# Two feed-forward layers behind a short convolution: the tiles that TensorE reads are moved to whole 128-byte lines

## The chip, the cores and the metric

The kernel runs on one core of a Trainium2 chip. The metric is the device time of one execution in microseconds (us), the median of the timed runs. The engines are TensorE (PE; its weight loads are PEld), VectorE (DVE), ScalarE (ACT), GpSimd (POOL) and the DMA engines, whose transfers are issued here by SyncE (SP) and, twice, by ScalarE. The core's own memory has 128 partitions; a tile lies at the same byte offset in each of them. That offset is what this change is about.

## The reference

A causal convolution over seven positions, with softmax weights for each of eight heads, then two feed-forward layers without residuals:

```python
w = exp(weight - max(weight)); w = w / (sum(w) + 1e-09)          # 8 x 7
x = einsum('hk,bskhg->bshg', w, windows of 7 positions of x)     # x: 4 x 4096 x 192
h = x @ moe_w_in;   g = max(h, 0)**2;       x = g @ moe_w_out    # 192 -> 2048 -> 192
h = x @ moe2_w_in;  g = max(0.01 * h, h);   x = g @ moe2_w_out
```

All of it is float32.

## The kernel before

The 16384 rows are cut into 32 tiles of 512. A tile goes through layer A (squared ReLU) and layer B (leaky ReLU); one layer of one tile is a phase, and the phases run A0, A1, then B and A in turn in a loop of 30 turns (lines 375 to 378), then B, B. The data is kept transposed: 128 + 64 features on the partitions, the 512 rows along them.

Each float32 operand is split into a rounded part (hi) and what is left (lo), and a product is made of three: hi x hi, lo x hi, hi x lo. Matmuls come in pairs: `both` (line 254) issues one on the lower 64 rows of the array (line 256) and one on the upper 64 (line 257), which run side by side into two banks, each with its own load of weights. `up` (line 269) makes two chunks of 128 of the 2048 hidden features out of `inp`, in 9 pairs; `down` (line 330) adds the same two chunks to the output, in 10 pairs, out of `g_hi` and `g_lo`. A phase has 8 steps p, each an `up` two steps ahead and a `down`. ScalarE empties the `up` banks into `act` (line 405) and rounds `g` to `g_hi` (line 413); VectorE makes `g` from `act` (692, 694) and `g_lo` (699), and does the convolution taps for the next tile (655) between them. At the end of a phase `leave_psum`, `turn_rest` and `add_rest` bring the output together in `rest_low`, `sum_low`, `rest_both`, `rest_swapped`, `y`, `y_rest`; those of layer A become the `inp` of layer B, those of B are stored (221, 223). SyncE's queue loads `x_raw`, `x_raw_rest` and the weights through `stage_in` and `stage_out`, copies halves of `inp` across (203) and stores the output.

The lead-in: PE multiplies `zeros` six times, then `first_rest` (317) makes the first tile's convolution of the last 64 features with the weights `diag` on `x_raw_first`, then five more products on `zeros`, then `up_first` (289), 18 pairs. At the same time VectorE runs seven taps into `conv` and ScalarE splits it into `inp` (489).

In every matmul the weights are `win_hi`, `win_lo`, `wout` (or `diag`, `zeros`), the moving operand of 512 columns is `inp`, `g_hi` or `g_lo` (or `x_raw_first`, `zeros`).

The tiles are declared at lines 68 to 110. They lie in the memory in that order, each from the next multiple of 32 bytes on.

Of the kernel before, what the change touches and what calls it, by code (L numbers as in the profile page):

```python
# [28 lines left out]
P = 128  # L29
UNIT = P // 2  # L30
UNITS = 3
TILE = 512
HALF = TILE // 2
# [9 lines left out]
def build(nc, x, x_first, x_rest, taps, w_in, w_out, out):  # L43

    tiles, _, width = x.shape
    TAPS = taps.shape[2]
    TAP_PAIRS = (TAPS + 1) // 2
# [8 lines left out]
    with ExitStack() as ctx:  # L56
        def sb(name, shape, dt=F32):
            return ctx.enter_context(nc.sbuf_tensor(name, shape, dt))

        def psum(name):  # L60
            return ctx.enter_context(nc.psum_tensor(name, [P, TILE], F32))
# [12 lines left out]
        stage_out = [sb(f"stage_out{s}", [P, QC, D]) for s in range(2)]  # L74

        zeros = sb("zeros", [P, TILE], F32R)
        tap_zero = sb("tap_zero", [P, 1])
        tap_unused = sb("tap_unused", [P, 1])

        tap_raw = sb("tap_raw", [P, 3, TAPS])  # L80
        tap_neg = sb("tap_neg", [P, 3])
        tap_exp = sb("tap_exp", [P, 3, TAPS])
        tap_sum = sb("tap_sum", [P, 3])
        tap_den = sb("tap_den", [P, 2])
        tap_inv = sb("tap_inv", [P, 2])
        tap_w = sb("tap_w", [P, 2, TAPS])
        ident = sb("ident", [P, 2, UNIT])
        diag = sb("diag", [P, TAP_PAIRS, P])
        x_raw_first = sb("x_raw_first", [P, width])
        x_raw = sb("x_raw", [P, width])  # L90
        x_raw_rest = sb("x_raw_rest", [P, TAPS - 1 + HALF])
        conv = sb("conv", [P, TILE])
        conv_rest = sb("conv_rest", [P, HALF])

        inp = [sb(f"inp{i}", [P, 2, UNITS, TILE], F32R) for i in range(2)]

# [8 lines left out]
        rest_swapped = sb("rest_swapped", [P, TILE])  # L108
        y = [sb(f"y{m}", [P, TILE]) for m in (A, B)]
        y_rest = [sb(f"y_rest{m}", [P, TILE]) for m in (A, B)]  # L110

        h_ps = [psum(f"h_ps{i}") for i in range(RING)]
        y_ps = [psum(f"y_ps{k}") for k in range(2)]
# [731 lines left out]
```

## Time and profile before

| | |
|---|---|
| timed runs | 2289.66, 2292.45, 2292.8 us; median 2292.45 |
| the profiled execution | 2290.16 us, of which its span is 2287.9 |
| PE busy | 2278.4 us, 19486 matmuls |
| PE weight loads | 1891.6 us |
| VectorE busy | 1807.4 us |
| ScalarE busy | 1454.9 us |
| HBM | 19.21 MB read, 12.58 MB written |

Busy is the time in which at least one instruction of an engine runs. Matmuls overlap one another, so a busy PE can still be fed faster or slower; what tells its speed is the distance from the start of one pair to the start of the next. The span goes from the first to the last instruction of the program; an execution is somewhat longer than its span.

### The profile page before, as it was taken

The page shows a single profiled execution, that of the slowest core. Times are in us where ns is not written, and L with a number is a line of the kernel's source. Part 1 is how long each engine was busy: PE and PEld are TensorE (multiplying, and loading weights), DVE is VectorE, ACT ScalarE, POOL GpSimd, SP SyncE. Part 2 cuts the span into 40 slices and gives each one's busy share as a digit, 9 for nine tenths or more (in the row PEclk, how much of TensorE's full clock was granted, in tenths as well). Part 3 has the DMA queues.
Part 4 walks back from the last instruction along what each step waited for, and adds up shares of the span by engine and source line. Part 5 has one row for each costly group of instructions (what it writes and reads, how often), then busy time and mean ns, then how long its engine had stood idle before and what let it go on. Part 6 is the DMA issues. An engine that isn't in the chain of part 4 may idle for free.

```text
span 2287.9 us, 52806 instructions
## 1 busy us (share of the span) xinstructions
PE 2278.4 (100%) x19486; PEld 1891.6 (83%) x19486; DVE 1807.4 (79%) x2923; ACT 1454.9 (64%) x2565; POOL 1.7 (0%) x9
## 2 busy tenths in 40 slices
PE   9999999999999999999999999999999999999999
PEld 7888888888888888888888888888888888888887
DVE  8977888778887778877788777887778877788876
ACT  7766666666666666666666666666666666666665
POOL 0000000000000000000000000000000000000000
PEclk9999999999999999999999999999999999999999
DMA  3101101011000110001100011011010010110100
GB/s 121 47 24 32 32 14 28 23 32 32 16 25 23 32 32 16 25 23 32 32 16 25 23 32 32 16 26 32 23 32 22 24 28 23 32 32 14 28 16 24
DMA packets 37157, 65.39 MB, mean 29 GB/s; under 512 B 4496, under 2 KB 8464, under 8 KB 37136
## 3 DMA queue, kind: packets, MB, share of 16 engines
q1 hardware_dynamic: 36848, 64.83, 10.6%
q8 instruction: 14, 0.23, 0.0%
q10 hardware_dynamic: 288, 0.28, 0.0%
q14 instruction: 7, 0.06, 0.0%
HBM read 19.21 MB, written 12.58 MB: 14 GB/s over the span
## 4 chain that ended last, share of the span: by engine, by line
PE 99%; ACT 0%; DMA 0%; DVE 0%; ACTq 0%; issue 0%
PE h_ps L256 45%; PE y_ps L256 30%; PE rest_ps L256 20%; PE h_ps L257 2%; PE y_ps L257 1%; PE rest_ps L257 1%; DMA x_raw_first<-x_first 0%; PE rest_ps L322 0%; ACT act L405 0%; ACT rest_low L453 0%; DVE rest_both L708 0%; DVE y_rest L722 0%; ACTq L56 0%; ACT rest_swapped L464 0%; ACT sum_low L457 0%
## 5 line engine op out<-in xcount | busy, mean ns | idle before, releaser
L256 PE MATMUL h_ps<-inp,win_hi 64*128 64x512 f32 x3072 | 1040.4, 392 | 1.0 <-ACT act L405 1.0
L257 PE MATMUL h_ps<-inp,win_hi 64*128 64x512 f32 x3072 | 1040.4, 392 | 0.0
L413 ACT ACTIVATE g_hi<-g 128x512 fp32r<-128x512 f32 x1024 | 636.0, 632 | 337.2 <-DVE g L694 165.2
L405 ACT ACTIVATE act<-h_ps 128x512 f32<-128x512 f32 x1024 | 554.8, 594 | 404.0 <-PE h_ps L257 396.4
L256 PE MATMUL y_ps<-g_hi,wout 64*128 64x512 f32 x2048 | 802.1, 392 | 0.0
L257 PE MATMUL y_ps<-g_hi,wout 64*128 64x512 f32 x2048 | 802.0, 392 | 0.0
L699 DVE TENSOR_TENSOR g_lo<-g,g_hi 128x512 fp32r<-128x512 f32 x1024 | 688.1, 690 | 133.3 <-ACT g_hi L413 92.0
L256 PEld LDWEIGHTS h_ps<-inp,win_hi 64*128 64x128 f32 x3072 | 564.3, 184 | 121.9 <-issue 1.5
L256 PE MATMUL h_ps<-inp,win_lo 64*128 64x512 f32 x1536 | 601.2, 392 | 0.0
L257 PE MATMUL h_ps<-inp,win_lo 64*128 64x512 f32 x1536 | 601.2, 392 | 0.0
L257 PEld LDWEIGHTS h_ps<-inp,win_hi 64*128 64x128 f32 x3072 | 564.3, 184 | 0.2
L692 DVE TENSOR_TENSOR g<-act 128x512 f32<-128x512 f32 x504 | 326.1, 688 | 181.8 <-ACT act L405 177.4
L256 PEld LDWEIGHTS y_ps<-g_hi,wout 64*128 64x128 f32 x2048 | 376.3, 184 | 80.6 <-DVE y L715 0.2
L256 PE MATMUL rest_ps<-g_hi,wout 64*128 64x512 f32 x1024 | 401.1, 392 | 0.6 <-ACT g_hi L413 0.6
L257 PE MATMUL rest_ps<-g_hi,wout 64*128 64x512 f32 x1024 | 401.1, 392 | 0.0
L256 PE MATMUL rest_ps<-g_lo,wout 64*128 64x512 f32 x1024 | 401.0, 392 | 0.0
L257 PE MATMUL rest_ps<-g_lo,wout 64*128 64x512 f32 x1024 | 401.0, 392 | 0.0
L257 PE MATMUL y_ps<-g_lo,wout 64*128 64x512 f32 x1024 | 401.0, 392 | 0.0
L256 PE MATMUL y_ps<-g_lo,wout 64*128 64x512 f32 x1024 | 401.0, 392 | 0.0
L694 DVE SCALAR_TENSOR_TENSOR g<-act 128x512 f32<-128x512 f32 x512 | 329.8, 684 | 68.6 <-ACT act L405 67.5
L257 PEld LDWEIGHTS y_ps<-g_hi,wout 64*128 64x128 f32 x2048 | 376.3, 184 | 0.0
L256 PEld LDWEIGHTS h_ps<-inp,win_lo 64*128 64x128 f32 x1536 | 282.2, 184 | 60.2 <-DVE win_lo L601 0.2
(64 smaller groups left out, 2248.7 us busy)
## 6 DMA issues: line engine op xcount, KB each, us to landing
inp<-inp SPq DMA_DIRECT2D x126, 256.0 KB, 3.8
x_raw<-x_tiles SPq DMA_DIRECT2D x32, 259.0 KB, 3.2
out_tiles<-y SPq DMA_DIRECT2D x32, 256.0 KB, 2.0
out_tiles<-y_rest SPq DMA_DIRECT2D x32, 128.0 KB, 2.3
x_raw_rest<-x_rest SPq DMA_DIRECT2D x31, 131.0 KB, 3.0
stage_in<-w_in_a SPq DMA_DIRECT2D x4, 384.0 KB, 4.0
stage_out<-w_out_a SPq DMA_DIRECT2D x4, 384.0 KB, 4.2
stage_in<-w_in_b SPq DMA_DIRECT2D x4, 384.0 KB, 4.1
```

Source lines behind the costliest of these rows:

```text
L256: nc.tensor.matmul(banks[0][:, :], left[0], right[0], start=start, stop=stop)
L257: return nc.tensor.matmul(banks[1][:, :], left[1], right[1], start=start, stop=stop)
L405: nc.scalar.activation(act[:, c % ACT_RING, :], h_ps[c % RING][:, :], ACT.Relu if m == A else ACT.Copy).then_inc(h_emptied, 1)
L413: nc.scalar.activation(g_hi[:, c % RING, :], g[:, c % RING, :], ACT.Copy).then_inc(g_hi_ready, 1)
L692: nc.vector.tensor_tensor(out_g, a, a, ALU.mult).then_inc(g_ready, 1)
L694: nc.vector.scalar_tensor_tensor(out_g, a, 0.01, a, ALU.mult, ALU.max).then_inc(g_ready, 1)
L699: nc.vector.tensor_tensor(g_lo[:, c % RING, :], g[:, c % RING, :], g_hi[:, c % RING, :].bitcast(F32), ALU.subtract).then_inc(g_lo_ready, 1)
```

## The change

The declarations change their order, nothing else: `ident` moves up behind `zeros`; then come `inp`, `act`, `g`, `g_hi`, `g_lo`, the sums and `y`, `y_rest`, `conv` and `conv_rest`; and behind them the small tiles of the lead-in: the taps, `diag`, `x_raw_first`, `x_raw`, `x_raw_rest`. No instruction, wait or transfer changes. The start of `inp` goes from byte 140448 to byte 129664 of each partition.

```diff
         zeros = sb("zeros", [P, TILE], F32R)
+        ident = sb("ident", [P, 2, UNIT])
+
+        inp = [sb(f"inp{i}", [P, 2, UNITS, TILE], F32R) for i in range(2)]
+
+        act = sb("act", [P, ACT_RING, TILE])
+        g = sb("g", [P, RING, TILE])
+        g_hi = sb("g_hi", [P, RING, TILE], F32R)
+        g_lo = sb("g_lo", [P, RING, TILE], F32R)
+
+        sum_low = sb("sum_low", [P, TILE])
+        rest_low = sb("rest_low", [P, TILE])
+        rest_both = sb("rest_both", [P, TILE])
+        rest_swapped = sb("rest_swapped", [P, TILE])
+        y = [sb(f"y{m}", [P, TILE]) for m in (A, B)]
+        y_rest = [sb(f"y_rest{m}", [P, TILE]) for m in (A, B)]
+
+        conv = sb("conv", [P, TILE])
+        conv_rest = sb("conv_rest", [P, HALF])
         tap_zero = sb("tap_zero", [P, 1])
         tap_unused = sb("tap_unused", [P, 1])
 
...
         tap_w = sb("tap_w", [P, 2, TAPS])
-        ident = sb("ident", [P, 2, UNIT])
         diag = sb("diag", [P, TAP_PAIRS, P])
         x_raw_first = sb("x_raw_first", [P, width])
         x_raw = sb("x_raw", [P, width])
         x_raw_rest = sb("x_raw_rest", [P, TAPS - 1 + HALF])
-        conv = sb("conv", [P, TILE])
-        conv_rest = sb("conv_rest", [P, HALF])
-
-
-
-
-        inp = [sb(f"inp{i}", [P, 2, UNITS, TILE], F32R) for i in range(2)]
-
-        act = sb("act", [P, ACT_RING, TILE])
...
```

## Rows read from the trace of the kernel before

**Rows 1.** The page, parts 1 and 2: busy time, granted clock by slice.
```profile
PE 2278.4 (100%) x19486; PEld 1891.6 (83%) x19486; DVE 1807.4 (79%) x2923; ACT 1454.9 (64%) x2565; POOL 1.7 (0%) x9
...
PEclk9999999999999999999999999999999999999999
```
**Rows 2.** The page, part 4: the chain that ended last, by engine.
```profile
PE 99%; ACT 0%; DMA 0%; DVE 0%; ACTq 0%; issue 0%
```
**Rows 3.** All waits of PE: us in total, times, longest.
```profile
PE y_ps L256 <- POOL zeros L569: 1.3, 1, 1.3
PE rest_ps L322 <- DMA x_raw_first<-x_first: 1.1, 1, 1.1
PE h_ps L256 <- ACT act L405: 1.0, 1, 1.0
PE rest_ps L256 <- ACT g_hi L413: 0.6, 1, 0.6
```
**Rows 4.** Timeline in the loop, first and last of 14 pairs: start, us.
```profile
999.75 0.39 PE L256 MATMUL rest_ps<-g_hi,wout 64*128 64x512 f32 x1
...
1002.79 0.39 PE L256 MATMUL h_ps<-inp,win_hi 64*128 64x512 f32 x1
```
**Rows 5.** Timeline of PE: the 19th pair and the last of the kernel.
```profile
15.71 0.47 PE L256 MATMUL h_ps<-inp,win_hi 64*128 64x512 f32 x1 [1.04 <-ACT act L405]
...
2282.15 0.39 PE L256 MATMUL y_ps<-g_hi,wout 64*128 64x512 f32 x1
```
**Rows 6.** Groups by line and shape: busy us, mean ns, then idle before.
```profile
L322 PE MATMUL rest_ps<-x_raw_first,diag 128*128 128x512 f32 x8 | 3.7, 605 | 1.1 <-DMA x_raw_first<-x_first 1.1
```
**Rows 7.** Timeline of PE in the lead-in: products on zeros, then on inp.
```profile
1.92 0.62 PE L256 MATMUL y_ps<-zeros 64*128 64x512 f32 x1
...
3.62 0.62 PE L256 MATMUL y_ps<-zeros 64*128 64x512 f32 x1
...
9.36 0.39 PE L256 MATMUL y_ps<-zeros 64*128 64x512 f32 x1
...
10.29 0.40 PE L256 MATMUL h_ps<-inp,win_hi 64*128 64x512 f32 x1
10.53 0.39 PE L256 MATMUL h_ps<-inp,win_hi 64*128 64x512 f32 x1
...
14.04 0.39 PE L256 MATMUL h_ps<-inp,win_hi 64*128 64x512 f32 x1
14.27 0.39 PE L256 MATMUL h_ps<-inp,win_hi 64*128 64x512 f32 x1
```
**Rows 8.** Stretches: us, busy us of PE, PEld, DVE, ACT, POOL; clock, DMA, GB/s.
```profile
10.50:14.20 3.70, 3.70 (x34) 2.83 (x32) 2.71 (x5) 3.17 (x5) 0.00 (x0) 1.00 0.85 207
95.00:166.10 71.10, 71.10 (x614) 59.03 (x612) 56.41 (x92) 45.05 (x80) 0.00 (x0) 1.00 0.10 27
1000.00:1600.00 600.00, 600.00 (x5146) 498.23 (x5144) 477.61 (x776) 379.43 (x669) 0.00 (x0) 1.00 0.09 25
```
**Rows 9.** Groups by line and shape on VectorE and ScalarE.
```profile
L699 DVE TENSOR_TENSOR g_lo<-g,g_hi 128x512 fp32r<-128x512 f32 x1024 | 688.1, 690 | 133.3 <-ACT g_hi L413 92.0
L413 ACT ACTIVATE g_hi<-g 128x512 fp32r<-128x512 f32 x1024 | 636.0, 632 | 337.2 <-DVE g L694 165.2 <-PE y_ps L257 102.1 <-DVE g L692 67.1
L397 ACT ACTIVATE wout<-stage_out 128x768 fp32r<-128x768 f32 x8 | 6.7, 837 | 0.0
L625 DVE TENSOR_TENSOR wout<-stage_out,wout 128x512 fp32r<-128x512 f32 x8 | 5.5, 684 | 0.0
```
**Rows 10.** Timeline in the lead-in: the last tap and the first split.
```profile
8.53 0.75 DVE L655 SCALAR_TENSOR_TENSOR conv<-x_raw,tap_exp,conv 128x512 f32<-128x512 f32 x1
...
9.32 0.72 ACT L489 ACTIVATE inp<-conv,tap_inv 128x512 fp32r<-128x512 f32 x1 [1.62 <-DVE conv L655]
```
**Rows 11.** The chain in order of time: start, us, what.
```profile
1.19 4.16 DMA x_raw_first<-x_first
...
2284.53 0.69 DVE y_rest L722
```
**Rows 12.** The page, part 6: transfers, KB each, us to landing.
```profile
out_tiles<-y SPq DMA_DIRECT2D x32, 256.0 KB, 2.0
out_tiles<-y_rest SPq DMA_DIRECT2D x32, 128.0 KB, 2.3
```

More of the change, by code:

```diff
@@ L76, in build @@
         zeros = sb("zeros", [P, TILE], F32R)
[L77 to L86, printed above, removed]
-        ident = sb("ident", [P, 2, UNIT])
[L88 to L91, printed above, removed]
-        conv = sb("conv", [P, TILE])
-        conv_rest = sb("conv_rest", [P, HALF])
+        ident = sb("ident", [P, 2, UNIT])
         inp = [sb(f"inp{i}", [P, 2, UNITS, TILE], F32R) for i in range(2)]
@@ L110, in build @@
         y_rest = [sb(f"y_rest{m}", [P, TILE]) for m in (A, B)]
+        conv = sb("conv", [P, TILE])
+        conv_rest = sb("conv_rest", [P, HALF])
+        tap_zero = sb("tap_zero", [P, 1])
+        tap_unused = sb("tap_unused", [P, 1])
+        tap_raw = sb("tap_raw", [P, 3, TAPS])
+        tap_neg = sb("tap_neg", [P, 3])
+        tap_exp = sb("tap_exp", [P, 3, TAPS])
+        tap_sum = sb("tap_sum", [P, 3])
+        tap_den = sb("tap_den", [P, 2])
+        tap_inv = sb("tap_inv", [P, 2])
+        tap_w = sb("tap_w", [P, 2, TAPS])
+        diag = sb("diag", [P, TAP_PAIRS, P])
+        x_raw_first = sb("x_raw_first", [P, width])
+        x_raw = sb("x_raw", [P, width])
+        x_raw_rest = sb("x_raw_rest", [P, TAPS - 1 + HALF])
         h_ps = [psum(f"h_ps{i}") for i in range(RING)]
```

## The prediction

> **What bounds the kernel now.** I read the page of the profile first. TensorE (PE) is busy for 2278.4 of 2287.9 us, in every one of the forty slices, at the full granted clock [rows 1]. The chain of work that ended last is PE for 99% [rows 2]. The list of waits says how much of PE's time is anybody else's: four waits, of 1.3, 1.1, 1.0 and 0.6 us, 4.0 us together, each of them once [rows 3]. So the time is the number of pairs multiplied by the spacing of pairs, with a lead-in and a tail.
>
> The number comes from the code: `up` issues 9 pairs for each of 8 p, `down` 10 pairs for each of 8 p (two chunks of five), so 19 x 8 = 152 pairs a phase, and 32 tiles x 2 layers = 64 phases: 9728 pairs, 19456 matmuls. The page's 19486 are these, 22 on `zeros` (11 pairs in the code) and 8 on `x_raw_first` [rows 1, 6].
>
> The spacing comes from the timeline of PE. From the pair at 999.75 to the one at 1002.79 us there are 13 spacings, 3.04 / 13 = 0.2338 us, rows being rounded to 0.01 [rows 4]. Over the long stretch it is finer: `up_first` has 18 pairs (10.29 to 14.27), the 19th starts at 15.71 and the last at 2282.15. That is 2266.44 us for 9709 spacings, 0.2334 each, with the wait of 0.6 us in it [rows 3, 5, 7]. Both kinds of moving operand, `g_hi` and `g_lo` (five pairs) and `inp` (nine), stand in the 14 rows of [rows 4], so they share one spacing.
>
> Check of the sum against the profiled execution: 10.29 to the first real pair + 17 spacings to 14.27 + 1.44 to the 19th pair + 2266.44 to the last one + 5.75 from there to the end (2282.15 to 2287.9) = 2287.9 us. The execution that was profiled took 2290.16, so 2.26 lie round its span. The three timed runs were 2289.66, 2292.45 and 2292.8; the four executions of this same program average 2291.3.
>
> **What the change does, with addresses.** No instruction is added, removed or moved; the 52806 of the page stay, in their order, with their waits and queues. Only start addresses differ. Within a partition the tiles lie in the order of their declarations, each starting at the next multiple of 32 bytes. The first stands at 16512 = 8 x 2048 + 128. Up to `zeros` every tile is a multiple of 128 bytes, and `zeros` stands at 127104 (remainder 128 by 2048, 0 by 128). Then before: 448 bytes of small tap tiles, `ident` 512, `diag` 2048, `x_raw_first` 2072, `x_raw` 2072, `x_raw_rest` 1048, `conv` 2048, `conv_rest` 1024, with roundings, and `inp` at 140448: remainder 1184 by 2048, 32 by 128. `inp`, `act`, `g`, `g_hi`, `g_lo`, the sums and `y` are multiples of 2048 from there on, so all have this remainder. After: `zeros` ends at 129152, `ident` takes 512, `inp` starts at 129664, remainder 640 by 2048 and 0 by 128, the others with it. `conv` goes from 32 to 0 by 128. The tap tiles, `diag`, `x_raw_first` and `x_raw` move by 73216 = 143 x 512 bytes and keep every remainder up to 512. So the change does what its words say for `inp`, `g_hi` and `g_lo`; the two other tiles that PE reads, `diag` and `x_raw_first`, stay 64 bytes off a line, and matter for 3.7 us only [rows 6].
>
> **Part 1, the moving reads of PE.** The price of a moved read is bounded by the nearest rows, and they are near: `zeros` stands on whole 128-byte lines, is moving operand and weights in one, has the same shape (64 x 512 against 64 x 128 weights, two halves), and runs at full clock, by its spacing, in the five products that keep PE warm. The last four start from 9.36 on, and the first `inp` pair at 10.29: 0.93 / 4 = 0.2325 us [rows 7]. The `inp` pairs behind it, 32 bytes off a line, run 10.53 to 14.04: 3.51 / 15 = 0.2340 [rows 7]. Rounding of the rows is 0.01 over four spacings, 2.5 ns each, so the two agree. By the rows the price of the alignment lies between -4 ns (0.2300 against 0.2340) and +1 ns (0.2350 against 0.2340) a pair; times 9727 that is -39 to +10 us. I take 0: four rounded starts are too coarse to tell 0.2325 from 0.2334, and the gap is not larger than the rounding. A second row argues the same way: in 10.5 to 14.2 us the DMA engines are 0.85 busy at 207 GB/s, in the loop 0.10 at 27 GB/s, with ScalarE and VectorE writing the tiles that PE reads, and the spacing is 0.233 to 0.234 in both [rows 4, 7, 8]. Nothing that shares the memory with PE shows in the spacing now, so there is nothing of that kind to give back.
>
> The level of the clock says the spacing is more than the bare stream: the first `zeros` pairs, with PE idle before them, start from 1.92 to 3.62 with four spacings, 0.425 each [rows 7]. The granted clock on the page doesn't resolve this stretch, but 512 columns in that time is the 1.2 GHz level. At the 2.4 GHz level a pair that only streamed would take half, 0.213; the pairs take 0.233. These 20 ns are there with `zeros`, on whole lines, too. The Trainium skill ("TensorE: Matmul & The Clock Gate", section "Wait — 56ns, not 53.3ns?") puts back-to-back matmuls of N columns at N / 2.4 GHz and some 2.5 ns, 215.8 ns for 512; if the start address were what keeps this kernel from that, the pairs would lose 17.5 ns each and the sum would be 2291.3 - 9727 x 0.0175 = 2121 us, an estimate from that page. The same skill speaks against this change: "SBUF - State Buffer" (section "Door 1: The DMA port swizzle", its note on cachelines) has lines of 16 bytes; 32 and 0 are both multiples of 16, a row of 2048 bytes is 128 such lines either way, and by that the sum is unchanged. By that rule the trace agrees, as far as 0.2325 and 0.2340 can tell.
>
> **Part 2, ScalarE and VectorE.** Their operands move as well. Rows of one shape on tiles at either remainder: VectorE 128x512, `wout<-stage_out` (both on whole lines) 684 ns, and `g_lo<-g,g_hi` (32 bytes off) 690. ScalarE: `wout<-stage_out` 128x768 on whole lines 837, `g_hi<-g` 128x512 off the line 632, so 256 elements more cost 205 ns, 0.80 ns each, and 512 elements are 410 ns and 222 of fixed cost: no sign of a line in either [rows 9]. VectorE's difference, 6 ns, is the bound I take for one instruction, to either side; the value is 0. In the loop this is hidden under PE: of 71.10 us (one pair of tiles) VectorE is busy 56.41 and ScalarE 45.05, and PE never waits [rows 8]. VectorE would have to take 71.10 / 56.41, 26% longer, to become the bound. If it is faster, PE gains nothing.
>
> **Part 3, lead-in and tail.** The chain there is `x_raw_first`'s transfer (from 1.19, 4.16 us [rows 11]), 3.7 us of `first_rest` [rows 6], five products on `zeros`, then `up_first` without a gap. The address of `x_raw_first` keeps its remainders, so I cost its transfer at nothing. VectorE's seven taps end at 9.28 and ScalarE's first split runs 9.32 to 10.04, 0.25 us ahead of the first real pair at 10.29 [rows 7, 10]. That cover hides what `conv`'s new place costs; beyond it each ns is paid once. The stalls of 1.0 and 0.6 us hang on three or four instructions of ScalarE and VectorE each, 6 ns apiece: under 0.05 us. The tail is five such instructions behind one another (`leave_psum`, `turn_rest`, `add_rest`), of which `y_rest` takes 0.69, again under 0.05 us, and a store that lands in 2.3 us [rows 11, 12]. Its 2048-byte rows leave from a new address; the nearest transfers are the other store, 2.0 us, and the load of `x_raw_first`, 4.16, so -0.3 to +1.9 us; I take 0. Transfers inside `inp` are hidden: PE waits for none of them [rows 3].
>
> **Sum.** 2287.9 + 0 + 0 + 0 = 2287.9 us of span, 2290.16 with what lies round it. I forecast the timed runs at the average of the four executions, 2291.3 us, with bounds of the small terms -0.4 and +2.0 us, and with 1.6 us to either side for the spread of executions (2289.66 to 2292.8).
>
> **The rivals.** (A) Faster: a read that starts off a 128-byte line touches 17 lines instead of 16, and each costs PE a share. Price: 1/17 of 0.2333 us = 13.7 ns, times 9727 = 133 us, so 2158 us; and if all that lies above the bare stream goes, 20 ns, 195 us, 2097 us. For it: the 20 ns are not explained by anything in the profile. Against: `zeros` on whole lines shows them as well [rows 7]. What survives of it is a partial gain of 0.5 to 4 ns, 5 to 39 us, 2252 to 2286 us. The clock could not give it back: it is granted in full already. Chance 0.09 for all of it.
>
> (B) Slower: after the change the moving rows begin on the same kind of boundary as the weights in `win_hi`, `win_lo` and `wout`, which stand on whole lines before and after, and each pair loads two sets of weights while it streams. If the two reads met in one memory bank, every pair would pay. One tick of the 1.2 GHz level is 0.83 ns, so 8 us, 2299 us; it decides the sign from 0.47 ns a pair (4.6 us / 9727). For it: nothing stands at remainder 640 in the trace. Against: the `zeros` products take weights and moving data from the very same lines and are no slower [rows 7]. Chance 0.06.
>
> (C) The change touches only times that PE's queue covers, or the lead and tail: the forecast, in effect, with up to 2 us either way. That the tiles don't land where they are said to is excluded by the sum of addresses above; it would also give no change.
>
> **How the numbers follow.** What a measurement of this kernel can tell from no change is about 0.2%, 4.6 us. No change within that 0.85, faster 0.09 (A), slower 0.06 (B). The range holds the whole of the first case, 2287.5 to 2297.0 us about the median of before, and leaves 0.15 outside; the unlikely tens of microseconds of A stay out.
>
> **What would show it.** In the profile of the changed kernel: 13 spacings of pairs in the loop again 3.03 to 3.04 us, and 600 us of the loop again holding about 5146 matmuls (A: over 5160 for a 1 ns gain; B: under 5130 for a 0.83 ns loss). Part 2: VectorE's 690 and ScalarE's 632 within 6 ns; PE's waits still four. Part 3: the first `inp` pair at 10.3 us, the last end 5.7 us behind the last pair. The prediction is wrong if the spacing isn't 0.233 to 0.234, which would mean that `zeros`, being all zeros and in a quiet part, was no fair stand-in for `inp`.

## The result, and the profile after

The changed kernel takes 2227.4 us, the median of four runs (2225.68 to 2227.84), against 2292.62 for the kernel before beside it: a ratio of 0.9717, 95% interval 0.9700 to 0.9734. That is 2.8% faster where no change was forecast. The execution that was profiled took 2227.52 us, its span is 2225.5.

The page after, parts 1 and 2, answers to [rows 1]:

```profile
PE 2215.9 (100%) x19486; PEld 2204.9 (99%) x19486; DVE 1802.2 (81%) x2923; ACT 1453.2 (65%) x2565; POOL 1.7 (0%) x9
...
PEclk9999999999999999999999999999999999999999
```

The same instructions, the same clock, PE still always busy, and 62.5 us less of it. The share of busy time is 100% in both and could not have shown this; the spacing of the pairs does. In the loop, on the timeline (start, us, instruction), answering to [rows 4]:

```profile
999.79 0.39 PE L254 MATMUL rest_ps<-g_hi,wout 64*128 64x512 f32 x1
999.84 0.39 PE L255 MATMUL rest_ps<-g_hi,wout 64*128 64x512 f32 x1
...
1002.74 0.39 PE L254 MATMUL h_ps<-inp,win_hi 64*128 64x512 f32 x1
```

13 spacings take 2.95 us, 0.2269 each; before they took 3.04. The stretch views are finer, and the rest of this document reads them (the stretch, its length in us, busy us of PE, PEld, DVE, ACT, POOL, each with the number of instructions, then clock, DMA share and GB/s), answering to [rows 8]:

```profile
95.00:166.10 71.10, 71.10 (x630) 71.10 (x628) 58.26 (x95) 45.76 (x82) 0.00 (x0) 1.00 0.10 27
1000.00:1600.00 600.00, 600.00 (x5297) 600.00 (x5295) 485.58 (x788) 390.26 (x689) 0.00 (x0) 1.00 0.10 28
```

5297 matmuls touch these 600 us where 5146 did. About three of the count are matmuls still running at the left edge, so the spacing of pairs is 1200 / (count - 3): 1200 / 5294 = 0.2267 us after, 1200 / 5143 = 0.2333 before. The bare stream, 512 columns at the 2.4 GHz level, is 0.2133 us; above it lie 13.3 ns a pair in place of 20.0.

The waits of PE are what they were, so nothing was taken off or put on any of them:

```profile
PE y_ps L254 <- POOL zeros L567: 1.3, 1, 1.3
PE rest_ps L320 <- DMA x_raw_first<-x_first: 1.2, 1, 1.2
PE h_ps L254 <- ACT act L403: 1.0, 1, 1.0
PE rest_ps L254 <- ACT g_hi L411: 0.7, 1, 0.7
```

The timeline of the four places that make up the sum, against [rows 5] and [rows 7]:

```profile
12.54 0.39 PE L254 MATMUL h_ps<-inp,win_hi 64*128 64x512 f32 x1
...
16.39 0.39 PE L254 MATMUL h_ps<-inp,win_hi 64*128 64x512 f32 x1
...
17.84 0.46 PE L254 MATMUL h_ps<-inp,win_hi 64*128 64x512 f32 x1 [1.04 <-ACT act L403]
...
2219.71 0.39 PE L254 MATMUL y_ps<-g_hi,wout 64*128 64x512 f32 x1
```

The 9709 spacings from the 19th pair to the last take 2201.87 us, 64.57 less. The lead-in gave back 2.25 us: the first pair on `inp` starts at 12.54, not 10.29, so the changed kernel is later there. The 17 spacings behind it are 0.13 shorter, the stall is 0.01 longer, the tail 0.04. Sum: -64.57 + 2.25 - 0.13 + 0.05 = -62.4 us, the difference of the spans.

The 2.25 us of the lead-in are the clock's. The group of the eight matmuls on `x_raw_first`, 3.7 us in [rows 6], is

```profile
L320 PE MATMUL rest_ps<-x_raw_first,diag 128*128 128x512 f32 x8 | 5.9, 900 | 1.2 <-DMA x_raw_first<-x_first 1.2
```

and their weight loads on the timeline start 0.85 apart up to 9.90 and 0.43 from there on:

```profile
9.05 0.34 PEld L320 LDWEIGHTS rest_ps<-x_raw_first,diag 128*128 128x128 f32 x1 [0.52 <-issue]
9.90 0.19 PEld L320 LDWEIGHTS rest_ps<-x_raw_first,diag 128*128 128x128 f32 x1 [0.52 <-issue]
10.33 0.19 PEld L320 LDWEIGHTS rest_ps<-x_raw_first,diag 128*128 128x128 f32 x1 [0.24 <-issue]
```

The step by a factor of two is the one between the 1.2 and the 2.4 GHz level; each of these plain float32 records takes about as long as two pairs (0.43 us beside 0.23), so 0.43 is the upper level here. PE had been idle since its sixth product on `zeros`. The kernel before, in its profile, was at the upper level there, 0.43 apart, after much the same pause (1.1 us). Other kernels below show the one or the other, with first tiles in the same places, so I don't put it down to the change; it fits the 2 to 3 us by which executions of one kernel differ (2289.66 and 2292.8).

### The profile page after: what moved, and what is told of

It is laid out like the page before. It is cut to its first block, busy times and chain, and to the rows that moved or that the text cites. A ratio compares the mean times of both kernels' runs of the same rounds, so it can differ in the third digit from the quotient of the medians.

```text
span 2225.5 us, 52806 instructions
## 1 busy us (share of the span) xinstructions
PE 2215.9 (100%) x19486; PEld 2204.9 (99%) x19486; DVE 1802.2 (81%) x2923; ACT 1453.2 (65%) x2565; POOL 1.7 (0%) x9
## 4 chain that ended last, share of the span: by engine, by line
PE 99%; ACT 0%; DMA 0%; DVE 0%; ACTq 0%; issue 0%
PE h_ps L254 37%; PE y_ps L254 24%; PE rest_ps L254 16%; PE h_ps L255 10%; PE y_ps L255 7%; PE rest_ps L255 5%; PE rest_ps L320 0%; DMA x_raw_first<-x_first 0%; ACT act L403 0%; ACT rest_low L451 0%; DVE rest_both L706 0%; DVE y_rest L720 0%; ACTq L56 0%; ACT sum_low L455 0%; ACT rest_swapped L462 0%
## 5 line engine op out<-in xcount | busy, mean ns | idle before, releaser
L254 PE MATMUL h_ps<-inp,win_hi 64*128 64x512 f32 x3072 | 1022.1, 386 | 1.0 <-ACT act L403 1.0
L255 PE MATMUL h_ps<-inp,win_hi 64*128 64x512 f32 x3072 | 1022.1, 386 | 0.0
L254 PE MATMUL y_ps<-g_hi,wout 64*128 64x512 f32 x2048 | 790.6, 386 | 0.0
L255 PE MATMUL y_ps<-g_hi,wout 64*128 64x512 f32 x2048 | 790.6, 386 | 0.0
L254 PE MATMUL h_ps<-inp,win_lo 64*128 64x512 f32 x1536 | 592.6, 386 | 0.0
L255 PE MATMUL h_ps<-inp,win_lo 64*128 64x512 f32 x1536 | 592.6, 386 | 0.0
L254 PE MATMUL rest_ps<-g_hi,wout 64*128 64x512 f32 x1024 | 395.3, 386 | 0.7 <-ACT g_hi L411 0.7
L255 PE MATMUL rest_ps<-g_hi,wout 64*128 64x512 f32 x1024 | 395.4, 386 | 0.0
L254 PE MATMUL rest_ps<-g_lo,wout 64*128 64x512 f32 x1024 | 395.3, 386 | 0.0
L255 PE MATMUL y_ps<-g_lo,wout 64*128 64x512 f32 x1024 | 395.3, 386 | 0.0
L255 PE MATMUL rest_ps<-g_lo,wout 64*128 64x512 f32 x1024 | 395.3, 386 | 0.0
L254 PE MATMUL y_ps<-g_lo,wout 64*128 64x512 f32 x1024 | 395.3, 386 | 0.0
```

Of the source, the lines that this page charges most:

```text
L254: nc.tensor.matmul(banks[0][:, :], left[0], right[0], start=start, stop=stop)
L255: return nc.tensor.matmul(banks[1][:, :], left[1], right[1], start=start, stop=stop)
```

## The experiments

The first theories: **L**, a pair costs 0.2267 us when its moving operand starts on a 128-byte line and 0.2333 when it doesn't; **M**, 640 by 2048 is a lucky place; **O**, the order of the small tiles does it. Later came **R**: what counts is the distance from the weights' address to the moving operand's. All weight slices (`win_hi`, `win_lo`, `wout`, in steps of 512 bytes) lie at remainder 128 by 256; below, distance is the remainder by 256 of (start of the moving tile - start of the weights). Before, 1184 - 128 = 1056, which is 32; after, 640 - 128 = 512, which is 0. Unused bytes are put in as

```diff
+        pad = sb("pad", [P, 24])          # 96 bytes, ahead of inp
         inp = [sb(f"inp{i}", [P, 2, UNITS, TILE], F32R) for i in range(2)]
```

and where an edit is told in bytes below, it is this one with another number. Where no interval is given the time is that of one execution, and the 600 us stretch of its profile is what is read. Executions of one program here differ by up to 3.3 us, so differences of that size between single ones aren't read.

**The old order on a line** (order_before_on_line; 96 bytes, as above, in the old order of tiles: `inp` at 1280, distance 128).

> The old order of the tiles with 96 unused bytes ahead of inp: inp, act, g, g_hi, g_lo and the sums start at remainder 0 by 128 (1280 by 2048), conv stays 32 off. Theory L (a pair of matmuls is spaced 0.2267 us when its moving operand starts on a 128-byte line and 0.2333 when it doesn't): 0.2267, about 2227 us. Theory M (the place by 2048 decides, 640 is a lucky one): 0.2333 or a third value, about 2292 us. Theory O (the order of the small tiles or conv does it): 0.2333, 2292 us.

```profile
1000.00:1600.00 600.00, 600.00 (x5168) 488.93 (x5166) 480.00 (x781) 380.86 (x672) 0.00 (x0) 1.00 0.09 25
```

2282.77 us (five runs), ratio 0.9959, interval 0.9945 to 0.9973: a seventh of the gain. 1200 / 5165 = 0.2323 us. Theory L, the idea in the words of the change, falls here: every tile that PE reads in the loop is on a 128-byte line, and 55 us are missing.

**The new order, 32 bytes off a line** (`[P, 8]`; distance 32).

> The new order with 32 unused bytes ahead of inp: everything from inp on is 32 bytes off a line (672 by 2048). Theory L: 0.2333 us a pair, about 2292 us. Theory M: between the two, near 0.2267 since 672 is close to 640. Theory O: 0.2267, about 2227 us.

```profile
1000.00:1600.00 600.00, 600.00 (x5146) 481.22 (x5144) 477.74 (x774) 379.06 (x667) 0.00 (x0) 1.00 0.09 25
```

2291.58 us: the kernel before, with the new order. Theory O is out, M's guess that 672 would be near 640 is too, and 32 bytes undo the whole change.

**64 bytes off** (`[P, 16]`; distance 64).

> The new order with 64 unused bytes ahead of inp: 64 bytes off a 128-byte line, but on a 64-byte line. Theory L as it stands: 0.2333 us a pair, about 2292 us. Theory L with a line of 64 bytes in place of 128: 0.2267, about 2227 us. Theory M leaves it open.

```profile
1000.00:1600.00 600.00, 600.00 (x5246) 489.13 (x5244) 485.19 (x788) 388.40 (x684) 0.00 (x0) 1.00 0.10 26
```

2247.07 us, 1200 / 5243 = 0.2289 us: off the line and faster than the old order on it, and neither of the two values that L allowed.

**Only the tiles of VectorE and ScalarE off.**

```diff
-        act = sb("act", [P, ACT_RING, TILE])
-        g = sb("g", [P, RING, TILE])
         g_hi = sb("g_hi", [P, RING, TILE], F32R)
         g_lo = sb("g_lo", [P, RING, TILE], F32R)
+        pad = sb("pad", [P, 8])
+        act = sb("act", [P, ACT_RING, TILE])
+        g = sb("g", [P, RING, TILE])
```

> The new order with inp, g_hi and g_lo on 128-byte lines, and act, g, the sums, y and conv, which PE never reads, 32 bytes off. Theory L: 0.2267 us a pair, about 2227 us. Theory V (ScalarE's and VectorE's accesses off a line take cycles of the memory from PE): 0.2333, about 2292 us, or between.

2225.84 us, the full gain. What `act`, `g`, the sums, `y` and `conv` stand on plays no part (the small tiles of the lead-in moved along with them); what is left is the tiles that PE itself reads.

**Everything shifted by 32 bytes** (the unused bytes ahead of `win_hi`, the first tile; distance stays 0).

> The new order with 32 unused bytes ahead of the very first tile: weights and moving tiles all shift together (weights 32 off, inp 672 by 2048), their distance stays. Theory R (what counts is the distance between the weights' address and the moving operand's, since both streams are read at once): 0.2267 us a pair, about 2227 us. Theory L2 (what counts is where the moving operand itself starts): as with only the moving tiles at 672, 0.2333 us, about 2292 us.

```profile
1000.00:1600.00 600.00, 600.00 (x5298) 495.89 (x5296) 485.57 (x788) 390.22 (x689) 0.00 (x0) 1.00 0.10 28
```

2227.46 us, the full gain, with `inp` at the very place by 2048 (672) that cost 64 us when the weights stayed behind. This is theory R, and against L and M.

**128, 512 and 640 bytes ahead of inp**: all on 128-byte lines, distances 128, 0 and 128.

> 128 unused bytes ahead of inp: remainder 768 by 2048, 0 by 256, 256 by 512. Moving operands on a 128-byte line. Theory L (128-byte lines alone): 0.2267 us, 2227 us. Theory 256 (a second size, 256 or more, counts as well, as 1280 with its 0.2324 us hints, which is 0 by 256 like this one): 0.2324 us, about 2282 us.

> 512 unused bytes ahead of inp: remainder 1152 by 2048, the same as 640 by 128, 256 and 512, and other by 1024. Theory L and theory 256 (with a second size up to 512): 0.2267 us, 2227 us. If the place by 1024 or 2048 counts: another value, up to 0.2333 us and 2292 us.

> 640 unused bytes ahead of inp: remainder 1280 by 2048, as the old order with 96 bytes had it, with the new order of the small tiles. If the remainder of the moving tiles decides: 0.2324 us, 2282 us, the same as there. If the old order's small tiles or conv (32 off there) cost the difference: 0.2267 us, 2227 us.

2282.25, 2227.66 and 2292.52 us. The first repeats the old order on a line, the second is the full gain. The third has the same distance as the first and takes 10 us more. It also has its moving tiles at the same place by 2048 as the old order on a line, 1280, which took 2282.77, so the place by 2048 doesn't decide between these two either. The timeline shows what it does:

```profile
1000.48 0.39 PE L256 MATMUL rest_ps<-g_hi,wout 64*128 64x512 f32 x1
...
1000.97 0.40 PE L255 MATMUL rest_ps<-g_hi,wout 64*128 64x512 f32 x1
```

The two halves of one pair, issued behind one another, start 0.49 us apart, the second-issued one first; the upper half of the array runs two pairs ahead of the lower and stays there to the end. In the kernel at 128 bytes the halves are side by side:

```profile
999.78 0.39 PE L255 MATMUL h_ps<-inp,win_hi 64*128 64x512 f32 x1
999.79 0.39 PE L256 MATMUL h_ps<-inp,win_hi 64*128 64x512 f32 x1
```

So at distance 128 there are two rhythms, 1200 / (5166 - 3) = 0.2324 and 1200 / (5146 - 3) = 0.2333 us.

**The kernel before, brought to distance 0 with nothing on a line** (before_distance_0).

```diff
+        pad = sb("pad", [P, 8])
         win_hi = [sb(f"win_hi{m}", [P, PAIRS, UNITS, P], F32R) for m in (A, B)]
...
+        pad_back = sb("pad_back", [P, 120])
         inp = [sb(f"inp{i}", [P, 2, UNITS, TILE], F32R) for i in range(2)]
```

> The old order, 32 unused bytes ahead of the first tile and 480 ahead of inp: the weights are 32 off a 128-byte line, inp, g_hi and g_lo stay 32 off as before, and the distance from weights to moving operand goes from 32 to 0 by 512 (it was 544 by 2048 at 1184 - 128... by 512 that is 32). Nothing is on a line. Theory R (distance 0 by 512 is the fast one): 0.2267 us a pair, about 2227 us. Theory L and L2 (the start of the moving operand on a line): 0.2333, about 2292 us.

```profile
1000.00:1600.00 600.00, 600.00 (x5298) 567.59 (x5296) 485.68 (x788) 390.10 (x689) 0.00 (x0) 1.00 0.10 28
```

2226.43 us (four runs), ratio 0.9711, interval 0.9694 to 0.9727. In the old order, with weights and moving tiles all 32 bytes off a line, it is as fast as the changed kernel. The line isn't the cause. (The difference of the starts by 2048 was 1056 before, not the 544 of the expectation; by 512 and by 256 both are 32.)

**The weights alone 32 off** (weights_32_off; `[P, 8]` ahead of `win_hi`, and 2016 bytes ahead of `inp`, so that this keeps 640 by 2048; distance -32, that is 224). `stage_in`, `stage_out`, `zeros` and `ident` lie between the two and move with the weights; PE reads none of them in the loop.

> The new order, weights 32 off a line, inp and the rest at remainder 640 by 2048 as in the changed kernel; distance -32, or 480 by 512. Theory L2 (only the moving operand's start counts): 0.2267 us, 2227 us. Theory R: not 0.2267; if it counts in both directions alike, near 0.2333 and 2292 us, else some value between.

```profile
1000.00:1600.00 600.00, 600.00 (x5146) 483.02 (x5144) 477.71 (x776) 379.62 (x669) 0.00 (x0) 1.00 0.09 25
```

2290.01 us. The moving tiles stand at the remainder that the changed kernel gives them, on their lines, and the whole gain is gone.

**256 and 384 bytes ahead of inp** (distances 0 and 128 by 256; 256 and 384 by 512).

> The new order with 256 unused bytes ahead of inp: distance 256 by 512, on a 128-byte line. Theory R with a period of 256 bytes: 0.2267 us, 2227 us. With a period of 512: another value, 0.232 to 0.233 as at distance 128, 2280 to 2292 us. Theory L says 2227 us.

> The new order with 384 unused bytes ahead of inp: distance 384 (-128) by 512. Theory R with a period of 256: as distance 128, 0.2324 us, 2282 us. With a period of 512: open, 2240 to 2292 us; it is faster than distance 128 only if the sign of the distance counts.

2227.53 and 2291.95 us. The fast value is there at 0, 256 and 512, and not at 128 or 64: as far as these points tell, it comes back every 256 bytes. At 384 the halves again run two pairs apart and the spacing is 0.2333.

**inp alone at distance 32**, all that follows at 0.

```diff
+        pad = sb("pad", [P, 8])
         inp = [sb(f"inp{i}", [P, 2, UNITS, TILE], F32R) for i in range(2)]
...
+        pad_back = sb("pad_back", [P, 504])
         act = sb("act", [P, ACT_RING, TILE])
```

> The new order with inp 32 bytes further (distance 32) and all that follows at distance 0 by 512. Theory R applied to each product by itself: the nine pairs of a step that stream inp are 0.2333 us apart, the ten that stream g_hi or g_lo 0.2267: mean 0.2298, 31 us above the changed kernel, about 2258 us. If a pair's spacing hangs on the tiles of its neighbours, or the whole stream falls into one rhythm: 0.2267 or 0.2333 throughout, 2227 or 2292 us.

```profile
1000.00:1600.00 600.00, 600.00 (x5178) 502.42 (x5176) 482.31 (x784) 382.33 (x674) 0.00 (x0) 1.00 0.10 25
```

2277.47 us, 1200 / 5175 = 0.2319. Neither expectation: more than each product paying for itself (0.2298), less than one rhythm for all. Nine pairs of nineteen at distance 32 cost 0.0052 / 0.0066, four fifths of what all nineteen do.

**448 columns in place of 512**, at distances 0 and 32.

```diff
-                nc.tensor.matmul(banks[0][:, :], left[0], right[0], start=start, stop=stop)
-                return nc.tensor.matmul(banks[1][:, :], left[1], right[1], start=start, stop=stop)
+                n = TILE if start else TILE - 64
+                nc.tensor.matmul(banks[0][:, 0:n], left[0], right[0][:, 0:n], start=start, stop=stop)
+                return nc.tensor.matmul(banks[1][:, 0:n], left[1], right[1][:, 0:n], start=start, stop=stop)
```

> The changed kernel, but all matmuls except the first of each sum stream 448 columns in place of 512, so 64 of the 512 rows of data get only a part of their sums; distance 0. Bare stream 448 / 2.4 GHz = 186.7 ns. If what is above it is fixed per load of weights (13.3 ns at distance 0): 200.0 ns. If it grows with the columns (1/16 of the stream): 198.3 ns. If VectorE becomes the bound, stalls appear between runs of pairs.

> The same with 448 columns (64 rows of data get only a part of their sums) and inp and what follows at distance 32. Fixed cost per load of weights (20 ns at distance 32): 206.7 ns. Growing with the columns (20/213.3 of the stream): 204.2 ns. Theory R asks that it be slower than at distance 0.

The results of both are incomplete in 64 of 512 rows; only the times are read. The same stretch of the two:

```profile
1000.00:1600.00 600.00, 599.13 (x5780) 540.34 (x5778) 521.64 (x860) 419.98 (x751) 0.00 (x0) 1.00 0.11 30
```

```profile
1000.00:1600.00 600.00, 600.00 (x5760) 540.83 (x5758) 520.84 (x859) 420.81 (x751) 0.00 (x0) 1.00 0.11 30
```

2047.4 and 2054.48 us; spacings 0.2077 and 0.2084 us. Of 152 pairs of a phase 10 still stream 512 columns, so the bare stream is (142 x 186.7 + 10 x 213.3) / 152 = 188.4 ns, and 19.3 and 20.0 ns lie above it. But PE is no longer free of stalls, in the kernel at distance 0 least of all. There every second phase has two long spacings, as here, where 0.42 us pass between two pairs that stand behind one another:

```profile
1058.56 0.36 PE L255 MATMUL h_ps<-inp,win_hi 64*128 64x448 f32 x1
...
1058.98 0.47 PE L255 MATMUL h_ps<-inp,win_hi 64*128 64x448 f32 x1
```

By the starts of all pairs in the 600 us, 20 spacings at distance 0 and 18 at distance 32 are over 0.26 us; without them the means are 0.2065 and 0.2079. So distance 0 keeps 0.7 ns of its 6.7 with the stalls and 1.3 without, and has lost most of its advantage either way, while distance 32 costs about what it did at 512 columns. That fits neither the fixed cost nor the growing one. Behind the pairs that still stream 512 columns the next starts after 0.234 us in both kernels, not after 0.2267 in the one. It leaves open whether distance 0 is good only where the length streamed also fits, or whether the rarer full-length pairs break the rhythm each time.

**96, 192 and 16 bytes of distance.** The last, since tiles start at multiples of 32, by rows that are 2304 bytes apart (nine times 256) and start four elements in:

```diff
-        inp = [sb(f"inp{i}", [P, 2, UNITS, TILE], F32R) for i in range(2)]
+        class Shifted:
+            def __init__(self, name, *dims):
+                self.t = sb(name, [P, *dims, TILE + 64], F32R)
+
+            def __getitem__(self, at):
+                cols = at[-1]
+                lo, hi = cols.start or 0, TILE if cols.stop is None else cols.stop
+                return self.t[(*at[:-1], slice(lo + 4, hi + 4))]
+
+        inp = [Shifted(f"inp{i}", 2, UNITS) for i in range(2)]
...
-        g_hi = sb("g_hi", [P, RING, TILE], F32R)
-        g_lo = sb("g_lo", [P, RING, TILE], F32R)
+        g_hi = Shifted("g_hi", RING)
+        g_lo = Shifted("g_lo", RING)
```

> The new order with 96 unused bytes ahead of inp: distance 96 by 256. Seen so far: 0 gives 0.2267 us, 32 and -32 0.2333, 64 0.2289, 128 0.2324 or 0.2333. If an odd multiple of 32 is the bad one: 0.2333 us, 2292 us. If the cost grows from 64 to 128: 0.230 to 0.232, 2256 to 2275 us.

> The new order with 192 unused bytes ahead of inp: distance 192 by 256. If the sign of the distance doesn't count, 192 is -64 and gives what 64 gave: 0.2289 us, about 2247 us. If the cost rises with the distance up to 256: 0.233 us, 2290 us.

> The rows of inp, g_hi and g_lo are 2304 bytes apart (a multiple of 256) and start 16 bytes in: distance 16 by 256 for each of them, everything else as in the changed kernel. If the loss starts at once: 0.229 to 0.2333 us, 2250 to 2292 us. If what counts is a unit of 32 bytes or more: 0.2267 us, 2227 us. A value below 0.2267 would be a version that beats both kernels.

2292.34, 2289.87 and 2273.9 us. Distance 192 is not like 64, so the sign counts; it isn't a cost that rises with the distance either, since 32 and 96 already have it in full. For distance 16 the stretch is

```profile
1000.00:1600.00 600.00, 600.00 (x5184) 486.47 (x5182) 481.59 (x783) 382.93 (x675) 0.00 (x0) 1.00 0.10 25
```

1200 / 5181 = 0.2316 us: three quarters of the gain are gone. This run changed two things, the start by sixteen bytes and the length of the rows, and none has rows of 2304 bytes at distance 0; what the sixteen bytes alone cost isn't shown. All that was seen, with 512 columns:

| distance by 256 | spacing, us | kernels |
|---|---|---|
| 0 | 0.2267 | after; at 512 and 256 bytes; all shifted by 32; vector tiles off; old order at distance 0 |
| 16, and rows 2304 bytes apart | 0.2316 | one |
| 32 | 0.2333 | before; new order 32 off |
| 64 | 0.2289 | new order 64 off |
| 96 | 0.2333 | one |
| 128 | 0.2324 | old order on a line; at 128 bytes |
| 128, halves two pairs apart | 0.2333 | at 640 and 384 bytes |
| 192 | 0.2333 | one |
| 224 | 0.2333 | weights 32 off |

Except at 0, each of these values rests on one kernel or two. No distance tried beats 0, so no version here is faster than the changed kernel.

## Why the prediction was wrong, point by point

**What bounds the kernel** held: the number of pairs times the spacing, with four waits of 4 us in all. What the change is worth is 9709 spacings by 6.65 ns, 64.6 us, of which the lead-in hid 2.25 in the execution that was profiled; the medians differ by 65.2.

**The addresses** come out the same, to the byte, when they are added up again from the declarations. But only remainders of single tiles were listed there. Two starts were given in one breath, weights at 128 and `inp` at 1184 going to 640, and their difference was never formed. By 256 it goes from 32 to 0.

**Part 1 is the step that failed.** It priced the moved reads by the products on `zeros`, bounded them at -4 to +1 ns a pair, and took 0; 6.7 ns were gained, outside of both bounds. The price of nothing took for granted that a start matters, if at all, by its own place. What matters is its distance from the weights' start, and there `zeros` was no stand-in for the `inp` of the kernel before: it is weights and moving operand at once, so its distance is 0, where `inp` had 32. By its distance it should have shown 0.2267, and it showed 0.2325. In the changed kernel the same four spacings run from

```profile
11.62 0.40 PE L254 MATMUL y_ps<-zeros 64*128 64x512 f32 x1
...
12.54 0.39 PE L254 MATMUL h_ps<-inp,win_hi 64*128 64x512 f32 x1
```

0.92 / 4 = 0.230 us, against 0.2325 before, with `zeros` unmoved, while its loop runs at 0.2267. In all twenty traces the three spacings between these products on `zeros` average 0.230 to 0.236 us, whatever the distance in the loop, so this row answers neither way. The 17 spacings right behind it differ as the loops do, 3.98 / 17 = 0.2341 before and 3.85 / 17 = 0.2265 after. Why the products on `zeros` don't show 0.2267 stays open; that so few pairs haven't found their rhythm is a guess. The rounding of the rows, 2.5 ns, was the smaller part of the error of 5.8. I took a bound from a row that can't resolve the two values between which it was to decide. The row that could, a long stretch at another distance, wasn't in the trace, and then the range should have stayed open towards the bare stream, 20 ns a pair.

The argument from traffic failed with it: the spacing was the same with the DMA engines busy and idle, and I concluded that nothing that shares the memory with PE shows in it. What the spacing hangs on is where PE's own two kinds of reads start, the moving tile's and the weights', and both are there in every pair. That a half's next load runs while its matmul streams is on the timeline of the changed kernel:

```profile
1000.25 0.39 PE L254 MATMUL y_ps<-g_hi,wout 64*128 64x512 f32 x1
1000.25 0.18 PEld L254 LDWEIGHTS y_ps<-g_lo,wout 64*128 64x128 f32 x1
```

That the address distance alone moves the spacing is shown by weights_32_off and before_distance_0. That the two reads meet in a bank of the memory would explain it, and no run shows it.

The 16-byte lines of the Trainium skill ("SBUF — State Buffer", the note on cachelines in "Door 1: The DMA port swizzle") were weighed as speaking against the change. As a forecast that misled: 32 and 0 are both multiples of 16, and the spacing went from 0.2333 to 0.2267 us. The estimate of 215.8 ns a pair, or 2121 us, from the Trainium skill ("TensorE: Matmul & The Clock Gate", "Wait — 56ns, not 53.3ns?") was not reached either: with 512 columns 226.7 is the best seen. The Trainium skill also says ("TensorE: Matmul & The Clock Gate", "Step-by-step: what each phase is for") that loading the next weights takes no read bandwidth from the running matmul. Here moving the weights alone by 32 bytes costs 62.6 us (2290.01 against 2227.4), which two reads that leave each other alone would not explain; the measurement decides.

**Part 2** held: VectorE's `g_lo` 690 ns before and after, ScalarE's `g_hi` 632 and 633:

```profile
L697 DVE TENSOR_TENSOR g_lo<-g,g_hi 128x512 fp32r<-128x512 f32 x1024 | 687.0, 690 | 106.8 <-ACT g_hi L411 64.8
L411 ACT ACTIVATE g_hi<-g 128x512 fp32r<-128x512 f32 x1024 | 636.4, 633 | 331.5 <-DVE g L692 184.9 <-PE y_ps L255 72.7 <-DVE g L690 69.9
```

**Part 3** held for the stalls and the tail, and missed 2.25 us in the lead-in: it had no term for the clock level at which `first_rest` runs.

**Rival A** had the sign and a wrong mechanism: a cost per 128-byte line, 13.7 ns, where 6.65 were gained. order_before_on_line (on the line, 0.2323) and before_distance_0 (off it, 0.2267) refute it, and it got 0.09. **Rival B** named the right pair of streams, weights and moving operand at the same kind of boundary, and guessed the sign the wrong way round: equal remainders are the fast case. **C**, the forecast, fell with Part 1.

## What to carry to other kernels

Where TensorE is the bound and loads weights for every matmul, look at the start addresses of the two streams relative to each other. In this kernel, with pairs of 64-row matmuls of 512 float32 columns, a difference that is a multiple of 256 bytes is worth 2.8% against one of 32, costs a few unused bytes, and is lost again by any later edit that moves one tile and not the other. Don't read "busy 100%" as "at its peak": take the spacing of starts over hundreds of us and set it against the bare stream; what is above it is the most that any change of the feeding can win; a change of place won a third of it here. And don't let four pairs behind a pause stand for nine thousand in a row. The result with 448 columns says that the gain may not carry over to another length.

## What the runs showed that was not expected

The spacing locks to a few values that depend on the distance and repeat: of the six kernels at distance 0 five have 5297 or 5298 matmuls in their 600 us and the sixth 5296, and four different distances (32, 96, 192, 224) all have 5146.

The two halves of the array are not tied together. In the kernels at distance 0 the second half starts 0.05 us behind the first (after) or level with it (all shifted by 32), at the same spacing. So PE's weight loads are busy for 600.00 of 600 us in the one and 495.89 in the other: a load takes 0.18 us, and two of them 0.05 apart cover a whole spacing of 0.2267, where two side by side leave a gap. That share tells nothing of the speed. At distance 128 the halves can slip apart by two whole pairs, 0.49 us, and this second rhythm costs about 10 us more. Why two kernels fall into it and two don't stays open, as does what the 13.3 ns are that distance 0 leaves above the bare stream.
